# Complex attention, switched experts and a bilinear layer on one core: the bilinear layer's first four pairs by plain products, and a fixed table for when operands are split

## The diff under test

The first four items (round 0, tile 0) no longer use the scheme. Their a and b are formed by plain products, 18 matmuls of 512 columns for an item, from the split blocks of `y` themselves, so no column sums are made in the passage: each of the three blocks is split right behind its copy out of PSUM. The combination of such an item is one multiplication on VectorE in place of five operations. Two more weight blocks are split for each of these items. The sums and splits of tile 0 in the scheme's form, which rounds 1 and 2 need, are made later, in items 5, 6 and 8, and because they come from `y`, the partial outputs of tile 0 go to free room in `raw` in place of `y`. Weight sums move from GpSimd to VectorE for the first two blocks. All later preparation is dealt out over the items by a table (`ahead` and `later`), in smaller portions. At the end of round 0 the output parts are multiplied by the gate on ScalarE, and in round 1 one VectorE operation scales and adds, where before VectorE added and ScalarE then scaled.

```diff
--- before.py
+++ after.py
@@ -1235,10 +1235,9 @@
             for c in range(KC):
                 act.wait(m_p[c])
                 m_y.append(act.done(ss.activation(y[:, c, bass.ds(at_act, CAP)], bank[YB0 + c][:, 0:CAP], ACT.Copy)))
-                if last and c == 1:
-                    columns_high(0, 1)
-                    columns_sum(0, 0, dve, m_y[1])
-                    columns_high(0, 0)
+                if last:
+                    plain_high(c)
+                    plain_low(c)
             return m_y
...
+        m_plain_h, m_plain_l, m_plain_w, m_plain, m_sum_read = ({} for _ in range(5))
+        NPL = 4
+        PLAIN_X = ((2, 1), (0, 3), (4, 5))
...
+        def plain_columns(x, c):
+            i, j = PLAIN_X[c]
+            return two(x[:, 0, 0:1], i * HT, j * HT, HT)
+
+        def y_tile(c):
+            return y[:, c, 0:TT].rearrange("p (i n) -> p i n", i=2)
+
+        def plain_high(c):
+            m_plain_h[c] = act.done(ss.activation(plain_columns(xch[0], c), y_tile(c), ACT.Copy))
+
+        def plain_low(c):
+            dve.wait(m_plain_h[c])
+            m_plain_l[c] = dve.done(tt(plain_columns(xcl[0], c), y_tile(c), z32(plain_columns(xch[0], c)), ALU.subtract))
...
+            if t == 0:
+                act.wait(m_plain[NPL - 1])
             m_xh[t, k_] = act.done(ss.activation(xch[t][:, 2 * k_:2 * k_ + 2, :], columns_from(t, k_), ACT.Copy))
...
+        def columns(t, *ks):
+            for k_ in ks:
+                if k_ in X_SUM:
+                    columns_sum(t, k_)
+                columns_high(t, k_)
+                columns_low(t, k_)
...
+        def weights_single(f):
+
+            x, (a0, a1, a2, b0, b1, b2) = raw_ab(f)
+            h_, l_ = lazy["wch"][:, f % NWS], lazy["wcl"][:, f % NWS]
+            split(h_[:, 0:2], l_[:, 0:2], two(x, b1, a0, P))
+            m_plain_w[f] = split(h_[:, 2:4], l_[:, 2:4], two(x, b2, a2, P))
+            if f < NPL:
+                m_plain_w[f] = split(h_[:, 4:6], l_[:, 4:6], two(x, b0, a1, P))
...
-        def prepare(f, q_):
-            weights_sum(f, q_)
-            weights_split(f)
-            split_o(f)
-            if f % GF == GF - 1 and f // GF + NRING < NG:
-                sp_wait(m_wo[f])
-                load_group(f // GF + NRING)
+        def group_read(f):
+            sp_wait(m_w[f])
+            sp_wait(m_wo[f])
+            load_group(f // GF + NRING)
...
-                prepare(f, pool)
+                weights_begin(f)
+                weights_single(f)
+                split_o(f)
...
         m_y = outputs(E - 1, True)
-        columns_low(0, 1)
-        columns_low(0, 0)
-        columns_sum(0, 3, dve)
-        columns_sum(0, 4, dve, m_y[KC - 1])
-        columns_high(0, 2)
-        columns_low(0, 2)
-        columns_high(0, 3)
-        columns_low(0, 3)
-        columns_high(0, 4)
-        columns_low(0, 4)
...
+            def plain_mm(k):
+
+                f = items[k][2]
+                banks = bank[2 * (k % 2):2 * (k % 2) + 2]
+                if k >= 2:
+                    pe.wait(m_prod_g[k - 2])
+                pe.wait(m_plain_w[f])
+                m_ab = []
+                for n_, o in enumerate(banks):
+                    for c in range(KC):
+                        for i, j in ALL:
+                            if k == 0:
+                                pe.wait((m_plain_h, m_plain_l)[j][c])
+                            m = nc.tensor.matmul(o[:, 0:TT], (wch, wcl)[i][:, f % NWS, PLAIN_W[n_][c], :],
+                                                 plain_columns((xch, xcl)[j][0], c), start=c == 0 and (i, j) == (0, 0),
+                                                 stop=c == KC - 1 and j == 1)
+                    m_ab.append(pe.done(m))
+                m_plain[f] = m_ab[1]
+                act.wait(m_ab[0])
                 if k:
-                    act.wait(m_shared[k - 1])
-                m_cross[k] = act.done(ss.activation(cross[:], halves2(B0[k % 2][:, 0:TT]), ACT.Copy))
+                    act.wait(m_prod_g[k - 1])
+                m_cross[k] = act.done(ss.activation(cross[:], halves2(banks[0][:, 0:TT]), ACT.Copy))
+                return banks
+
+            def plain_gates(k, banks):
+
+                dve.wait(m_cross[k], m_plain[items[k][2]])
+                if k:
+                    dve.wait(m_g[k - 1])
+                m_prod_g[k] = m_shared[k] = m_read_r[k] = dve.done(
+                    tt(left[:], cross[:], halves2(banks[1][:, 0:TT]), ALU.mult))
...
+            def part_of(t, s):
+
+                if t == 0:
+                    at = 2 * GA + GO + s % 2 * DM
+                    return raw[s // 2][:, at:at + DM].rearrange("p (c n) -> p c n", c=KC)
+                at = (t * NS + s) * P
+                return y[:, :, at:at + P]
+
+            def scale_parts(t):
+
+                for s in range(NS):
+                    at = t * NS + s
+                    act.wait(m_part[at], m_rows)
+                    m_part[at] = act.done(ss.activation(part_of(t, s), part_of(t, s), ACT.Copy, scale=gate2[:, at:at + 1]))
+
             def leave(r, t, s):
 
                 o = bank[4 + s][:, 0:DM]
                 at = t * NS + s
-                part = y[:, :, at * P:(at + 1) * P]
+                part = part_of(t, s)
                 o3 = o.rearrange("p (c n) -> p c n", c=KC)
                 if r == 0:
-                    act.wait(m_end[r, t, s], *[m_xl[t, k_] for k_ in range(NXC // 2)])
+                    act.wait(m_end[r, t, s], *[m_xl[t, k_] for k_ in range(NXC // 2) if (t, k_) in m_xl])
                     m_gone[r, t, s] = m_part[at] = act.done(ss.activation(part, o3, ACT.Copy))
                 elif r < NR - 1:
                     dve.wait(m_end[r, t, s], m_part[at])
-                    m_gone[r, t, s] = dve.done(tt(part, o3, part, ALU.add))
-                    act.wait(m_gone[r, t, s], m_rows)
-                    m_part[at] = act.done(ss.activation(part, part, ACT.Copy, scale=gate2[:, at:at + 1]))
+                    m_gone[r, t, s] = m_part[at] = dve.done(stt(out=part, in0=o3, scalar=gate2[:, at:at + 1], in1=part,
+                                                                op0=ALU.mult, op1=ALU.add))
...
-            COLUMNS = [(), (), (1, 2, 0), (3, 4)]
-            COMING = {f - GF: [f] for f in range(GF, FR)}
-            for f in range(FR, NF2):
-                r, i = divmod(f, FR)
-                COMING[FR * NTT * r - FR + (i + 1 if i else -2)] = [f]
-            TAGS = NF2 - 2
+            TAGS = FR * NTT
 
             def ahead(k):
 
-                r, t, f = items[k]
-                for f_ in COMING.get(k, ()):
-                    prepare(f_, dve)
-                if t < NTT - 1 and r == 0:
-                    for k_ in COLUMNS[f]:
-                        if k_ in X_SUM:
-                            columns_sum(t + 1, k_, dve)
-                        columns_high(t + 1, k_)
-                        columns_low(t + 1, k_)
-                if k == FR + 1:
+                if k == 0:
+                    weights_begin(2)
+                    weights_single(2)
+                    split_o(2)
                     tag_rows()
+                elif k == 1:
+                    weights_begin(3)
+                    weights_single(3)
+                    split_o(3)
+                    weights_sum(0)
+                    weights_low(0)
+                elif k == 2:
+                    weights_sum(1)
+                    weights_low(1)
+                    group_read(1)
+                    columns(1, 1, 2, 0)
+                elif k == 3:
+                    columns(1, 3, 4)
+                    weights_sum(2)
+                    weights_low(2)
+                elif k == 4:
+                    weights_sum(3)
+                    weights_low(3)
+                    group_read(3)
+                elif k == 5:
+                    columns(2, 1, 2)
+                    columns(0, 0)
+                elif k == 6:
+                    columns(2, 0)
+                    columns(0, 3)
+                elif k == 7:
+                    columns(2, 3, 4)
+                elif k == 8:
+                    columns(0, 4)
...
+            def later(k):
+
+                for r in range(1, NR):
+                    f = r * FR
+                    i = k - (r - 1) * FR * NTT
+                    if i == 8:
+                        weights_begin(f)
+                        weights_single(f)
+                    elif i == 9:
+                        weights_sum(f)
+                        weights_low(f)
+                    elif i == 10:
+                        weights_begin(f + 1)
+                        weights_single(f + 1)
+                        weights_sum(f + 1)
+                    elif i == 11:
+                        weights_low(f + 1)
+                        split_o(f)
+                        split_o(f + 1)
+                        if f // GF + NRING < NG:
+                            group_read(f + 1)
+                    elif i == 12:
```

(114 more changed lines are left out.)

## What the kernel has to compute

```python
x = attention(q, k, v, a_re, a_im)               # 1536 x 384
logits = x @ w_gate                              # 8 experts, the best one for each token
...
h = np.maximum(np.einsum('ecd,edf->ecf', disp, w1), 0.0)
y = np.einsum('ecf,efd->ecd', h, w2)
out[i] = gate_w[i] * y[expert_idx[i], pos[i]]    # kept tokens, zero for the rest
...
a = x @ w_a                                      # 1536 x 1536
b = x @ w_b
return (a * b @ w_out).astype(np.float32)
```

## Baseline

| what | value |
|---|---|
| time, median of 3 runs | 600.6 us (599.3 to 620.63) |
| the profiled execution, its own time | 599.17 us |
| its span | 597.9 us |
| TensorE matmul busy | 536.6 us (90%) |
| VectorE busy | 479.2 us (80%) |
| ScalarE busy | 309.9 us (52%) |
| chain that ended last | PE 62%, DVE 23%, ACT 10%, issue 2% |
| mean granted TensorE clock | 0.965 |

### Its profile

One profiled execution on the slowest core, in us unless ns is written; L12 is line 12 of the kernel. 1 busy time (PEld: TensorE's weight loads), 2 busy tenths in 40 slices (PEclk: granted clock), 3 DMA queues, 4 the chain that ended last, 5 costly groups with the idle time before them and its releaser, 6 DMA issues.

```text
span 597.9 us, 11488 instructions
## 1 busy us (share of the span) xinstructions
PE 536.6 (90%) x4283; PEld 504.3 (84%) x4284; DVE 479.2 (80%) x1109; ACT 309.9 (52%) x720; POOL 53.3 (9%) x68
## 2 busy tenths in 40 slices
PE   2659996799999899999999969878989999799996
PEld 1327764799999899999999968878989999699995
DVE  5999999888798897777777978786885868857574
ACT  5656665855565687877777833333342434411211
POOL 1000000001211220000000300071000000002022
PEclk9777898999999999999999989999999999989999
DMA  8999033597231266677666484000220000000011
GB/s 311 262 389 321 15 158 86 185 297 187 66 86 52 80 210 215 226 250 250 228 202 213 126 22 138 1 1 1 81 80 1 1 1 2 1 1 36 17 54 53
DMA packets 46327, 73.36 MB, mean 123 GB/s; under 512 B 16520, under 2 KB 38792, under 8 KB 45384
## 3 DMA queue, kind: packets, MB, share of 16 engines
q1 hardware_dynamic: 44360, 67.97, 36.8%
q0 software_dynamic: 1920, 4.75, 2.5%
HBM read 55.76 MB, written 16.97 MB: 122 GB/s over the span
## 4 chain that ended last, share of the span: by engine, by line
PE 62%; DVE 23%; ACT 10%; issue 2%; DMA 1%; POOL 1%; SPq 0%; DVEq 0%; ACTq 0%; POOLq 0%
PE psum L1457 14%; PE psum L1138 11%; PE psum L1194 11%; PE psum L1558 8%; PE psum L912 4%; PE psum L713 4%; PE psum L863 3%; PE psum L914 3%; PE psum L284 2%; DVE left L1533 2%; DVE left L1535 2%; DVE region L376 2%; ACT gh L1542 2%; PE psum L285 2%; DVE left L1529 2%
## 5 line engine op out<-in xcount | busy, mean ns | idle before, releaser
L1457 PE MATMUL psum<-xch,wch 128*128 128x256 f32 x396 | 113.7, 291 | 20.6 <-ACT cross L1488 12.8
L1457 PE MATMUL psum<-xch,wcl 128*128 128x256 f32 x396 | 111.4, 285 | 0.0
L1457 PE MATMUL psum<-xcl,wch 128*128 128x256 f32 x396 | 107.0, 285 | 0.0
L1457 PEld LDWEIGHTS psum<-xch,wch 128*128 128x128 f32 x396 | 76.0, 192 | 25.3 <-ACT cross L1488 15.4
L1542 ACT ACTIVATE gh<-left 128x512 fp32r<-128x512 f32 x36 | 22.6, 629 | 115.6 <-DVE left L1535 115.6
L1457 PEld LDWEIGHTS psum<-xch,wcl 128*128 128x128 f32 x396 | 75.9, 192 | 0.0
L1457 PEld LDWEIGHTS psum<-xcl,wch 128*128 128x128 f32 x396 | 74.0, 193 | 0.1
L1138 PE MATMUL psum<-xh,w1h 128*128 128x224 f32 x192 | 52.7, 275 | 1.5 <-DVE xl L1017 1.5
L1194 PE MATMUL psum<-hh,w2h 128*128 128x224 f32 x192 | 53.8, 280 | 0.0
L1138 PE MATMUL psum<-xh,w1l 128*128 128x224 f32 x192 | 52.7, 274 | 0.0
L1138 PE MATMUL psum<-xl,w1h 128*128 128x224 f32 x192 | 52.7, 274 | 0.0
(11 more groups left out here) (209 smaller groups left out, 1414.6 us busy)
## 6 DMA issues: line engine op xcount, KB each, us to landing
raw<-w SPq DMA_DIRECT2D x14, 1536.0 KB, 6.5
sorted_x<-region SPq DMA_DIRECT2D x8, 579.0 KB, 14.1
queries<-qk SPq DMA_DIRECT2D x4, 1152.0 KB, 25.6
xrow<-sorted_x SPq DMA_DIRECT2D x7, 579.0 KB, 6.8
region<-x_rows SPq DMA_DIRECT2D x14, 288.0 KB, 3.4
queries<-w SPq DMA_DIRECT2D x2, 1536.0 KB, 14.6
x_rows<-region SPq DMA_DIRECT2D x5, 576.0 KB, 3.3
region<-a SPq DMA_DIRECT2D x2, 1152.0 KB, 9.6
```

The source lines that it names most:

```text
L1457: m = nc.tensor.matmul(o, (wch, wcl)[i][:, f % NWS, w_, :], (xch, xcl)[j][t][:, x, :], start=start and n_ == 0, stop=stop and n_ == len(pa ...
```

## Measured

New time over old: 0.9895, so faster.

The changed kernel took 593.11 us (median; 591.82 to 595.69) against 603.2 us for the kernel before in the same comparison; the ratio is 0.9895 with a 95% interval of 0.9853 to 0.9938. It is faster by about 1%, some 6 us of 600, where 2.3% (587 us) were forecast. Some executions of every kernel run some per cent longer at a lower granted clock; all ratios leave them out, but one of 620.63 us is still in the 603.2 us, and the other three took 599.3, 600.6 and 605.81 us.

A forecast was written before the change was run, and what follows sets the result against it. TensorE was taken to set the steady pace, but VectorE, with its sums, low parts and turns with ScalarE, to bound round 0. 600.6 - 9 (round 0, passage included) - 4.5 (round 2's start) = 587 us, range 579 to 595 us.

The forecast's parts named there:

- In round 0 TensorE does not set the pace: Round 0 of the bilinear layer: about 24 us lost to VectorE's sums, low parts and turns with ScalarE.
- The passage returns 2 us, and 1.5 us of slow matmuls: Passage before item 0: most of two gaps (0.81, 1.85 us) goes, 2 us; slow matmuls after the gap, 1.5 us more.
- VectorE is freed of 9 us, about 4 us of extra splits come back, and of the 24 us lost in round 0 9 return: Round 0: four plain items free VectorE about 2.2 us each; extra splits cost 4 us; 9 of 24 return, passage included.
- Items 5 to 8 at 7 to 8 us each: Round 0, items 5 to 8: tile 0's sums now fall there, making each 7 to 8 us instead of 6.05 us.
- Round 2's start returns 4 to 5 us: Round 2's start: 7 us lost; spreading weight splits and dropping ScalarE's scaling return 4 to 5 us.
- The way to the other side: Items 5 to 8: two sets of column sums stretch them to 11 us, TensorE's clock falls; costs some 18 us, 604 us.
- the forecast 0.1 to 0.2 us: Round 0's four plain items: estimated extra TensorE time each, for 18 x 512 columns against 33 x 256.

The follow-up runs named there:

- the old table alone: Changed kernel with only round 2's weights prepared as before: block 8 whole in item 18, blocks 9, 10, 11 in items 22, 23, 24; 591.83 us, ratio 0.9837.

## Afterwards

### Why the prediction was right in its direction and wrong in its size

Forecast were 587 us with a range of 579 to 595 us. The measured 593.11 us lies in it, but the gain is 1% in place of 2.3%. The main cause of the measured outcome is that two gains are real and over a third of one is handed back. (Here a turn is a chain over two engines: VectorE sums, ScalarE copies the high part of the sum, VectorE subtracts to get the low part and idles until the copy is there. "Item n" in a time is the start of ScalarE's high part of that item's product, counted from the experts' last matmul.) The scaling of output parts, which ScalarE no longer does ahead of a high part that TensorE waits for, and the dealt-out weight splits bring 5.4 us in rounds 1 and 2. With only these two put back, the kernel took 598.1 us (ratio 0.9962) in place of 593.11 us (0.9895). The plain products and the shorter passage bring 6.2 us at item 0, of which 2.6 us are lost again by item 15, because round 0 is bound by VectorE: what the change took from it came back as other operations and as turns with ScalarE. With the same operations ordered so that the turns of the column sums are hidden, the kernel took 586.25 us (0.9775).

**"In round 0 TensorE does not set the pace": right.** With nine of ten waits of VectorE for the columns' high parts hidden by another order, the bilinear layer ended 7.2 us earlier. About 1.2 us of that came through TensorE, whose slow matmuls at item 4 were gone too. Letting TensorE alone start item 4's first products earlier gave nothing that the times show (592.95 us).

**"The passage returns 2 us, and 1.5 us of slow matmuls": too little.** Item 0 came 6.22 us earlier (7.49 us in place of 13.71 us). I had counted TensorE's two gaps and the slow matmuls, 3.5 us. The product itself was ready 4.30 us earlier, since VectorE's five operations for the combination, which are one multiplication in a plain item, also leave the way. The rest, 1.92 us, is ScalarE's work for the weights of block 2, which stood ahead of the high part and no longer does; a part of block 2's preparation thus moved behind item 0.

**"VectorE is freed of 9 us, about 4 us of extra splits come back, and of the 24 us lost in round 0 9 return": this step failed.** By item 15, where both kernels have done the same preparation, 3.6 us had returned. The relief was as forecast: 2.2 us for each plain item, and between items 0 and 15 (with three plain ones) the operations of the combination fell from 43.7 us busy to 36.8 us. What came back was forecast too small. Over this stretch VectorE was busy 80.2 us before and 80.8 us after, so all of the relief was filled again, and it idled 22.7 and 24.9 us (windows of before and of after: length, busy time of TensorE, its weight loads, VectorE, ScalarE and GpSimd):

```profile
356.30:459.27 102.97, 92.25 (x652) 89.73 (x653) 80.24 (x156) 37.30 (x73) 13.54 (x12) 0.98 0.15 45
```
```profile
351.76:457.36 105.60, 93.22 (x617) 87.84 (x616) 80.75 (x152) 43.42 (x84) 13.96 (x12) 0.98 0.14 46
```

These groups of VectorE changed in it, before and then after (line, engine, operation, shapes and count; busy us and mean ns; idle us before them and releaser):

```profile
L1017 DVE TENSOR_TENSOR wcl<-wsum,wch 128x640 fp32r<-128x640 f32 x6 | 5.0, 825 | 0.8 <-ACT wch L1015 0.2
L1305 DVE TENSOR_TENSOR xcl<-xsum,xch 128x512 fp32r<-128x512 f32 x6 | 4.1, 692 | 4.2 <-ACT xch L1299 4.2
L1289 DVE TENSOR_TENSOR xsum<-y 128x512 f32<-128x512 f32 x6 | 4.1, 684 | 0.0
L1320 DVE TENSOR_TENSOR wsum<-raw 128x256 f32<-128x256 f32 x5 | 2.1, 418 | 0.0
```
```profile
L1017 DVE TENSOR_TENSOR wcl<-wsum,wch 128x640 fp32r<-128x640 f32 x8 | 6.6, 825 | 5.0 <-ACT wch L1015 5.0
L1319 DVE TENSOR_TENSOR xcl<-xsum,xch 128x512 fp32r<-128x512 f32 x9 | 6.2, 693 | 6.3 <-ACT xch L1313 6.3
L1302 DVE TENSOR_TENSOR xsum<-y 128x512 f32<-128x512 f32 x9 | 6.2, 684 | 0.0
L1357 DVE TENSOR_TENSOR wsum<-raw 128x256 f32<-128x256 f32 x8 | 3.3, 418 | 0.0
```

Sums and low parts of the columns rise by 4.2 us, the size forecast. The weights were not in the sum at all: their sums are now made for eight blocks in place of five (three operations each, 3.3 us more; before, GpSimd made those of blocks 0 and 1, and block 2's came ahead of item 0's high part), and their low parts rise by 1.6 us. Some small operations went the other way. Nor did the sum price the turns: the idle time ahead of the low parts of column sums and weight sums rises from 5.0 to 11.3 us. In return, VectorE waits 3.7 us less for TensorE's products and their copies (4.0 us before, 0.3 us after). Before, a low part of raw weights stood between a weight sum and its low part, and ScalarE's high part was made behind it. In the table the sum is followed at once by the part that waits for it. With tile 0's sums and splits left out of the loop the kernel took 585.73 and 587.02 us and was 5.7 us ahead in the layer. No run gives the weight sums back to GpSimd or hides their turns (5.0 us), so what these are worth is read from the rows alone.

**"Items 5 to 8 at 7 to 8 us each": nearly right.** They took 7.9, 8.3, 8.3 and 7.0 us.

**"Round 2's start returns 4 to 5 us": right in its size, half right in its cause.** From item 15 on 5.45 us returned, but only 3.8 us of them at round 2's start (items 23 to 27). The other 1.7 us came in round 1, where ScalarE scaled output parts in items 16 and 20 as well. I had credited the spread weight splits and the scaling together. The scaling is what matters: put back alone it costs 3.75 us in the trace (597.77 us, ratio 0.9961), and the old table alone even saves 1.2 us in its trace (591.83 us, 0.9837, which the times do not tell from the changed kernel). The table helps only together with the scaling: with both put back the gap before item 24 is 3.09 us in place of 2.45 us and the clock falls.

**The way to the other side (items 5 to 8 at 11 us each, 604 us) did not come.** They stayed under 9 us. The granted clock did fall once within the layer, behind the gap of 4.73 us before item 4, but for a dozen matmuls only.

By the Trainium skill, page "TensorE: Matmul & The Clock Gate", section "Wait — 56ns, not 53.3ns?", back-to-back matmuls of N columns start N / 1.2 GHz apart at the low clock, and N / 2.4 GHz plus 2.5 ns apart at the high one. Here matmuls of 256 columns started 213 ns apart behind the gaps, which agrees with the low level (1.2 GHz); at the high level the traces show 118 ns where the rule gives 109 ns, and 233 ns in place of 216 ns for 512 columns. The plain items cost TensorE 0.24 us more each (4.20 against 3.96 us), above the forecast 0.1 to 0.2 us.

What stays open: why the times fell by about 6 us and the layer by 9.0 us. In the two traces 1.6 us of the difference lie in the unchanged experts, whose first matmuls ran at a lower granted clock (0.72 and 0.85 in 208 to 216 us) in the trace of after. Four other kernels with the same experts took as long there as the kernel before (133.2 us), so this part is not the change's; how often it falls on either kernel is not known.

### What to carry to other kernels

When an engine's chain is stretched by turns with another engine, price each moved operation by its busy time and by the wait it opens, and put independent work between the producer and the consumer of each turn: here the order of unchanged operations was worth as much (7 us) as the change itself (6 us). Count all that moves onto the bound engine, also what another engine did before (the weight sums of two blocks, on GpSimd). Work that one engine does in bulk ahead of a short step on which the busiest engine waits can cost its full length, however idle that engine is on average: ScalarE was at 52%, and 2.13 us of scaling in the wrong place opened a gap of 2.45 to 3.09 us. And a gain at the head of a stage counts only as far as the stage behind it is not bound by another engine.

### What the runs showed of the hardware

At item 24 a slightly longer gap of TensorE cost far more. Behind 2.45 us of idle at item 24, with the old scaling alone, the granted clock stayed at 1.00. Behind 3.08 and 3.09 us at the same item, in the kernel before and in that with the old table and the old scaling, it was low in the next windows (of the latter):

```profile
520.00:525.00 5.00, 1.91 (x11) 1.71 (x10) 3.61 (x8) 3.13 (x6) 0.00 (x0) 0.76 0.00 0
525.00:530.00 5.00, 5.00 (x21) 5.00 (x21) 2.23 (x4) 0.63 (x1) 0.00 (x0) 0.55 0.01 3
530.00:535.00 5.00, 5.00 (x42) 5.00 (x41) 2.71 (x5) 0.60 (x1) 0.00 (x0) 1.00 0.00 0
```

From 525 to 530 us 21 matmuls ran where the next 5 us held 42. The gap was 0.64 us longer, and the two edits together cost 2.84 us more than the sum of each alone.

But the length of a gap does not decide it. With the column sums issued first, a gap of 3.37 us before item 4 was followed by matmuls 0.12 us apart, at a clock of 1.00. In the kernel before, one of 2.46 us at item 1 was followed by six matmuls at that distance and then by slow ones, 0.21 us apart, in a stretch with a mean clock of 0.83 (355 to 360 us). The first row is of the reordered kernel, the second of the kernel before:

```profile
371.96 0.39 PE L1481 MATMUL psum<-xch,wch 128*128 128x256 f32 x1 [3.37 <-DVE left L1539]
```
```profile
357.44 0.39 PE L1457 MATMUL psum<-xch,wch 128*128 128x256 f32 x1 [2.46 <-ACT cross L1488]
```

Nor does it set how long the low clock lasts: behind gaps of 4.73 and 4.72 us at the same item, in the changed kernel and in that with the old scaling, a dozen matmuls were slow in one and two dozen in the other, which made the next product 1.2 us later. So a single trace can differ by that much behind a gap, whatever was edited. What beside the gap's length decides is not shown here.
